# Attention into a mixture of experts: thresholds, row constant and first low part of k on VectorE, no early units, new order

### What is the reference?

```python
# q, k, v: (4, 8, 576, 64); tau = 0.02
scores = scale * q @ k.transpose(0, 1, 3, 2)            # scale = 1/8
thresh = max(scores, -1, keepdims=True) - tau
scores = where(scores >= thresh, scores, -1e9)
attn = exp(scores - max(scores, -1, keepdims=True))
attn = attn / (sum(attn, -1, keepdims=True) + 1e-09)
x = (attn @ v) laid out as (2304, 512)
# domain_probs: (2304, 4); w1: (4, 512, 1024); w2: (4, 1024, 512)
p = domain_probs / (sum(domain_probs, -1, keepdims=True) + 1e-09)
out = 0
for e in range(4):
    out += p[:, e:e + 1] * (relu(x @ w1[e]) @ w2[e])
```

### What does the change do?

The threshold of a unit (one value in each of 128 rows) is computed by VectorE and not by ScalarE. The small constant is added to the row's sum by VectorE, directly ahead of its reciprocal, and not by GpSimd. The low part of the first k is computed by VectorE (`k_lo_dve`), those of all later ones still by GpSimd. EARLY goes from 3 to 0, so all units of the second chunk are done among the experts, with the one score tile `s_ps`. All constants of the order are other ones, and the model that makes it has new durations for `thr`, `rec` and `k_lo_dve` and another rule between steps that land at the same time.

```diff
--- before.py
+++ after.py
@@ -42,7 +42,7 @@
           (3, 3, 0, 576, (0, 384, 0, 384)))
 PT_COLS = 768
 DVE_FROM = (len(CHUNKS) - 1) * E * PIECES
-EARLY = 3
+EARLY = 0
 
 
 class Pair:
@@ -209,13 +209,13 @@
 
 
 
-ALONE = dict(load=-4.8, q_hi=8.39, q_lo=12.4, k_hi=0.51, k_lo=-8.08, v_hi=8.36, v_lo=-1.65, max=9.17, thr=11.83,
-             exp=7.51, mask=6.84, eps=8.04, rec=0.42, norm=20.48, tr=-2.41, phi=5.82, plo=7.84, pv=13.77, xo=17.62,
-             xs=10.27, x_hi=4.88, x_lo=7.99)
-AMONG = dict(load=-9.57, q_hi=1.94, q_lo=1.96, k_hi=-3.03, k_lo=-7.62, v_hi=-2.41, v_lo=5.96, max=-1.29, thr=-1.0,
-             exp=8.31, mask=2.72, eps=1.37, rec=6.04, norm=-1.68, tr=10.24, phi=7.34, plo=7.7, pv=12.16, xo=6.29,
-             xs=15.65, x_hi=9.79, x_lo=9.94)
-PLAN = dict(first=-1.79, period=2.89, experts=16.98, end=13.3, weights=31.7, weight=8.16, prob=21.1)
+ALONE = dict(load=-9.58, q_hi=6.24, q_lo=16.9, k_hi=3.19, k_lo=-5.05, v_hi=7.8, v_lo=-7.05, max=7.48, thr=16.58,
+             exp=9.73, mask=14.89, eps=11.82, rec=0.41, norm=25.81, tr=-3.84, phi=12.87, plo=8.73, pv=18.85,
+             xo=23.42, xs=7.11, x_hi=0.71, x_lo=7.48)
+AMONG = dict(load=-9.73, q_hi=2.13, q_lo=6.73, k_hi=-6.56, k_lo=-8.85, v_hi=-5.72, v_lo=7.39, max=-2.85, thr=-2.6,
+             exp=8.58, mask=2.91, eps=-2.89, rec=7.65, norm=-1.63, tr=10.81, phi=8.04, plo=-0.34, pv=12.11, xo=4.75,
+             xs=15.23, x_hi=9.65, x_lo=8.74)
+PLAN = dict(first=3.59, period=2.76, experts=17.92, end=13.35, weights=35.63, weight=8.82, prob=19.0)
 
 
 def halves_of(u):
@@ -248,7 +248,7 @@
     def unit(t, u, at):
         pair = UNIT_PAIR[u]
         add(t, "s", u)
-        for name in ("max", "thr", "exp", "mask", "eps", "rec", "norm"):
+        for name in ("max", "thr", "exp", "mask", "rec", "norm"):
             add(t + at[name], name, u)
         for half in halves_of(u):
             for name in ("tr", "phi") if pair.solid else ("tr", "phi", "plo"):
@@ -262,7 +262,7 @@
                 add(t + at["load"] + 0.1, "q_load", turn)
                 add(t + at["load"] + 4, "v32_load" if pair.solid else "v_load", turn)
                 for name in ("k_hi", "k_lo", "q_hi", "q_lo") + (() if pair.solid else ("v_hi", "v_lo")):
-                    add(t + at[name], name, turn)
+                    add(t + at[name], k_low(turn) if name == "k_lo" else name, turn)
         for part in pair.parts:
             if part.unit == u:
                 for name in ("pv", "xo", "xs"):
@@ -323,14 +323,14 @@
 
 
 ENGINE = dict(q_load="SP", k_load="SP", v_load="SP", v32_load="SP", w_load="SP", store="SP",
-              k_lo="POOL", v_lo="POOL", eps="POOL", norm="POOL", x_lo="POOL", wlo="POOL",
+              k_lo="POOL", k_lo_dve="DVE", v_lo="POOL", norm="POOL", x_lo="POOL", wlo="POOL",
               s="PE", tr="PE", pv="PE", pv32="PE", up="PE", down="PE",
-              q_hi="ACT", k_hi="ACT", v_hi="ACT", thr="ACT", exp="ACT", phi="ACT", xo="ACT", x_hi="ACT", hhi="ACT", whi="ACT",
-              q_lo="DVE", max="DVE", mask="DVE", rec="DVE", plo="DVE", xs="DVE", x_lo32="DVE", hlo="DVE", acc="DVE", wlo_dve="DVE", prob="DVE")
+              q_hi="ACT", k_hi="ACT", v_hi="ACT", exp="ACT", phi="ACT", xo="ACT", x_hi="ACT", hhi="ACT", whi="ACT",
+              q_lo="DVE", max="DVE", mask="DVE", rec="DVE", thr="DVE", plo="DVE", xs="DVE", x_lo32="DVE", hlo="DVE", acc="DVE", wlo_dve="DVE", prob="DVE")
 TAKES = dict(q_load=1.2, k_load=1.2, v_load=1.2, v32_load=1.2, w_load=0.6, store=0.6,
-             k_lo=1.45, v_lo=0.9, thr=0.22, eps=0.22, norm=1.1, wlo=1.32,
+             k_lo=1.45, k_lo_dve=0.75, v_lo=0.9, thr=0.18, norm=1.1, wlo=1.32,
              pv32=1.1, down=1.37, k_hi=0.68, v_hi=0.47, exp=0.75, whi=0.63,
-             max=0.76, mask=0.9, rec=0.17, acc=0.76, wlo_dve=0.93, prob=3.6)
+             max=0.76, mask=0.9, rec=0.4, acc=0.76, wlo_dve=0.93, prob=3.6)
 
 TURNS_TAKE = dict(tr=(0.8, 0.25, 0.53), phi=(0.6, 0.28, 0.71), plo=(0.69, 0.29, 0.98))
 LANDS = 2.4
@@ -367,7 +367,9 @@
 
     if name == "prob":
         return [("max", 4)]
-    if name in ("q_load", "k_load", "v_load"):
+    if name == "k_load":
+        return [(k_low(x - 1), x - 1)] if x else []
+    if name in ("q_load", "v_load"):
         return [(name[0] + "_lo", x - 1)] if x else []
     if name == "v32_load":
         return [("pv32", last_unit(x - 2))] if x >= 2 else []
@@ -381,11 +383,11 @@
         return [(name[0] + "_load", x)] + ([("s", last_unit(x - 2))] if x >= 2 else [])
     if name == "v_hi":
         return [("v_load", x)] + ([("pv", PARTS[PARTS_TO[x - 2] - 1])] if PARTS_TO[x - 2] else [])
-    if name in ("q_lo", "k_lo", "v_lo"):
+    if name in ("q_lo", "k_lo", "k_lo_dve", "v_lo"):
         return [(name[0] + "_hi", x)]
     if name == "s":
         turns = [turn for turn, _ in operands(x)]
-        return ([(lo, turn) for turn in turns for lo in ("q_lo", "k_lo")]
+        return ([(lo, turn) for turn in turns for lo in ("q_lo", k_low(turn))]
                 + ([("mask", slot_before(x))] if slot_before(x) >= 0 else []))
     if name == "exp":
         return [("max", x)] + ([whole("tr", p_before(x))] if p_before(x) is not None else [])
@@ -401,8 +403,8 @@
         return [("tr", x, half)] + ([("pv", PARTS[parts_before(x) - 1])] if parts_before(x) else [])
     if name == "plo":
         return [("phi", x, half)]
-    if name in ("max", "thr", "eps", "rec", "norm"):
-        return [(dict(max="s", thr="max", eps="mask", rec="eps", norm="rec")[name], x)]
+    if name in ("max", "thr", "rec", "norm"):
+        return [(dict(max="s", thr="max", rec="mask", norm="rec")[name], x)]
     if name == "pv":
         return [whole("plo", x.unit), ("v_lo", x.turn),
                 ("xs", PARTS[x.index - 2]) if x.index >= 2 else x_low(PAIRS[SOLID_PAIRS - 2 + x.index])]
@@ -442,6 +444,11 @@
     return [("acc", x)]
 
 
+def k_low(turn):
+
+    return "k_lo" if turn else "k_lo_dve"
+
+
 def low(m):
     return ("wlo_dve" if lo_on_dve(m) else "wlo", m)
 
@@ -507,7 +514,7 @@
                 order.append((name, step[1:]))
                 landing.append((free[engine] + (LANDS if engine == "SP" else PASSES), len(order), step))
         now = min([landed[0] for landed in landing] + [t for t in free.values() if t > now])
-        for landed in sorted(landed for landed in landing if landed[0] <= now):
+        for landed in sorted((landed for landed in landing if landed[0] <= now), key=lambda landed: landed[:2]):
             landing.remove(landed)
             release(landed[2])
     return order
@@ -729,10 +736,6 @@
                     pool.wait_ge(s_vhi, turn - TURNS32 + 1)
                     gp.tensor_tensor(v_hl[turn % 2][:, :, other_rows(turn)], v_raw[:],
                                      v_hl[turn % 2][:, :, main_rows(turn)], ALU.subtract).then_inc(s_vlo, 1)
-                elif name == "eps":
-                    u, = x
-                    pool.wait_ge(s_mask, u + 1)
-                    gp.tensor_scalar(col(total, u), col(total, u), 1.0, EPS, ALU.mult, ALU.add).then_inc(s_eps, 1)
                 elif name == "norm":
                     u, = x
                     pool.wait_ge(s_rec, u + 1)
@@ -893,10 +896,6 @@
                     if PARTS_TO[turn - 2]:
                         act.wait_ge(s_pv, PARTS_TO[turn - 2])
                     run(v_hl[turn % 2][:, :, main_rows(turn)], v_raw[:], copy).then_inc(s_vhi, 1)
-                elif name == "thr":
-                    u, = x
-                    act.wait_ge(s_max, u + 1)
-                    run(col(thr, u), col(neg_m, u), ACT.Identity, bias=tau_col[:, 2:3], scale=-1.0).then_inc(s_thr, 1)
                 elif name == "exp":
                     u, = x
                     act.wait_ge(s_max, u + 1)
@@ -972,6 +971,10 @@
                     lo = q_hl[turn % 2][HD:P, q_cols(turn)]
                     ve.scalar_tensor_tensor(out=lo, in0=q_raw[HD:P, 0:n], scalar=tau_col[HD:P, 3:4],
                                             in1=lo.bitcast(F32), op0=ALU.mult, op1=ALU.subtract).then_inc(s_qlo, 1)
+                elif name == "k_lo_dve":
+                    turn, = x
+                    dve.wait_ge(s_khi, turn + 1)
+                    ve.tensor_tensor(k_ll[turn % 2][:], k_raw[:], k_hh[turn % 2][:], ALU.subtract).then_inc(s_klo, 1)
                 elif name == "prob":
                     dve.wait_ge(s_dp_ld, 16)
                     ve.tensor_reduce(dp_sum, dp_in, AX.X, ALU.add).then_inc(s_dp, 1)
@@ -986,6 +989,11 @@
                     u, = x
                     dve.wait_ge(s_s, u + 1)
                     ve.tensor_reduce(col(neg_m, u), s_slot(u), AX.XY, ALU.max, negate=True).then_inc(s_max, 1)
+                elif name == "thr":
+                    u, = x
+                    dve.wait_ge(s_max, u + 1)
+                    ve.tensor_scalar(col(thr, u), col(neg_m, u), -1.0, tau_col[:, 2:3], ALU.mult, ALU.add
+                                     ).then_inc(s_thr, 1)
                 elif name == "mask":
                     u, = x
```

(2 more changed lines are left out.)

### What does the profiler show before the change?

One profiled execution on the slowest core, in us unless ns is written; L12 is line 12 of the kernel. 1 busy time (PEld: TensorE's weight loads), 2 busy tenths in 40 slices (PEclk: granted clock), 3 DMA queues, 4 the chain that ended last, 5 costly groups with the idle time before them and its releaser, 6 DMA issues.

```text
span 1094.4 us, 17024 instructions
## 1 busy us (share of the span) xinstructions
PE 1063.5 (97%) x5752; PEld 932.3 (85%) x5752; DVE 630.8 (58%) x1216; ACT 587.4 (54%) x1137; POOL 661.6 (60%) x804
## 2 busy tenths in 40 slices
PE   5799999999999999999999999999999999999998
PEld 4798898999888888888898999998888888888887
DVE  5877686767758777777666767762122133343331
ACT  6786576757766647567465667554233242241330
POOL 6776677777886949668387878765454352222220
PEclk9999999999999999999999999999999999999999
DMA  5543343444543423323343434224242244233311
GB/s 152 147 127 98 104 137 117 121 135 142 160 138 108 131 82 105 112 70 121 98 135 104 116 112 136 77 89 133 85 127 87 68 112 148 87 106 96 106 58 38
DMA packets 96788, 121.08 MB, mean 111 GB/s; under 512 B 41152, under 2 KB 45248, under 8 KB 96704
## 3 DMA queue, kind: packets, MB, share of 16 engines
q1 hardware_dynamic: 96400, 119.68, 37.0%
q10 hardware_dynamic: 304, 0.33, 0.1%
HBM read 115.25 MB, written 4.72 MB: 110 GB/s over the span
## 4 chain that ended last, share of the span: by engine, by line
PE 83%; POOL 6%; DVE 4%; ACT 2%; issue 2%; DMA 2%; SPq 1%; ACTq 0%; DVEq 0%
PE e_ps L860 12%; PE e_ps L862 12%; PE e_ps L861 12%; PE e_ps L847 10%; PE e_ps L845 10%; PE e_ps L846 10%; PE t_ps L791 5%; PE s_ps L779 3%; PE x_ps L818 3%; PE s_ps L780 3%; POOL w_lo L757 3%; PE x_ps L820 2%; DVE q_hl L973 1%; DMA stage<-w 1%; POOL p L745 1%
## 5 line engine op out<-in xcount | busy, mean ns | idle before, releaser
L757 POOL TENSOR_TENSOR w_lo<-stage,w_hi 128x512 fp32r<-128x512 f32 x272 | 356.0, 1317 | 244.1 <-ACT w_hi L951 241.0
L951 ACT ACTIVATE w_hi<-stage 128x512 fp32r<-128x512 f32 x320 | 194.0, 625 | 174.3 <-PE e_ps L862 115.4
L845 PE MATMUL e_ps<-x_hi,w_hi 128*128 128x512 f32 (+1 forms) x640 | 240.5, 376 | 0.0
L847 PE MATMUL e_ps<-x_hi,w_lo 128*128 128x512 f32 (+1 forms) x640 | 236.4, 369 | 0.0
L846 PE MATMUL e_ps<-x_lo,w_hi 128*128 128x512 f32 (+1 forms) x640 | 236.1, 369 | 0.0
L860 PE MATMUL e_ps<-w_hi,h_hi 128*128 128x512 f32 x576 | 229.8, 399 | 0.0
L862 PE MATMUL e_ps<-w_hi,h_lo 128*128 128x512 f32 x576 | 225.0, 391 | 0.0
L861 PE MATMUL e_ps<-w_lo,h_hi 128*128 128x512 f32 x576 | 224.7, 390 | 0.0
L1032 DVE SCALAR_TENSOR_TENSOR h_lo<-e_ps,h_hi 128x512 fp32r<-128x512 f32 (+1 forms) x160 | 101.9, 637 | 136.1 <-ACT h_hi L941 135.0
L941 ACT ACTIVATE h_hi<-e_ps 128x512 fp32r<-128x512 f32 (+1 forms) x160 | 88.3, 552 | 107.3 <-PE e_ps L847 106.9
L847 PEld LDWEIGHTS e_ps<-x_hi,w_lo 128*128 128x128 f32 x640 | 120.5, 188 | 15.4
(11 more groups left out here) (63 smaller groups left out, 1482.8 us busy)
## 6 DMA issues: line engine op xcount, KB each, us to landing
stage<-w SPq DMA_DIRECT2D x320, 256.0 KB, 2.9
k_raw<-kT SPq DMA_DIRECT2D x94, 144.0 KB, 2.8
v_raw<-v SPq DMA_DIRECT2D x40, 128.0 KB, 2.2
out<-acc SPq DMA_DIRECT2D x18, 256.0 KB, 2.0
q_raw<-qT SPq DMA_DIRECT2D x32, 144.0 KB, 3.0
q_raw<-qT SPq DMA_DIRECT2D x16, 96.0 KB, 2.6
v_raw<-v SPq DMA_DIRECT2D x80, 16.0 KB, 2.2
q_raw<-qT SPq DMA_DIRECT2D x16, 80.0 KB, 2.3
```

The costliest lines, as they stand in the source:

```text
L757: gp.tensor_tensor(w_lo[:, m % RING, :], stage[:, m % STAGES, :], w_hi[:, m % RING, :], ALU.subtract).then_inc(s_wl, 1)
L845: mm(ps[:, 0:n], w_hi[:, piece, tile], x_hi[:, k, cols], start=k == 0, stop=False)
L847: op = mm(ps[:, 0:n], w_lo[:, piece, tile], x_hi[:, k, cols], start=False, stop=k == KT - 1)
L951: run(w_hi[:, m % RING, :], stage[:, m % STAGES, :], copy).then_inc(s_wh, 1)
```

### What were the times without the change?

| | |
|---|---|
| median of 3 runs | 1097.27 us (1097.25 to 1097.64) |
| the profiled execution's own time, and its span | 1096.14 us, 1094.4 us |
| TensorE matmuls (PE), busy | 1063.5 us, 97% |
| TensorE weight loads (PEld), busy | 932.3 us, 85% |
| VectorE (DVE), busy | 630.8 us, 58% |
| ScalarE (ACT), busy | 587.4 us, 54% |
| GpSimd (POOL), busy | 661.6 us, 60% |
| share of the chain that ended last | PE 83%, POOL 6%, DVE 4%, ACT 2%, issue 2%, DMA 2% |
| TensorE's wait before its first matmul | 8.4 us |
| first expert matmul starts | 88.24 us |

### Did it help?

Run time went down by 0.58%.

The changed kernel takes 1091.15 us (median of 5, 1088.70 to 1092.38) against 1097.27 us before (five executions, 1095.25 to 1098.15); the ratio is 0.9942, with a 95% interval of 0.9928 to 0.9956. By the ratio that is 6.4 us less, between 4.8 and 7.9 us; the two medians differ by 6.1 us. Run once more beside the experiments, the same kernel took 1092.01 us, ratio 0.9950 (0.9939 to 0.9962).

The account below looks back on a forecast made before the run. TensorE, busy 1063.5 of 1094.4 us, was taken to bound nearly everything, leaving 31 us idle to win from. Terms 0.6 + 0.5 + 2 = 3.1 us took 1097.3 to 1094.2 us, range 1088.5 to 1099.5.

Parts of the forecast that it names:

- the start: Before the first matmul: low parts of k and q in line on VectorE, k first, end about 0.6 us earlier.
- the shorter chain of a unit: Each attention unit's chain: ScalarE loses a 0.29 us threshold, GpSimd the 0.19 us constant; counted as 0.5 us of gain.
- the passage from attention alone to the experts: Without early units experts start sooner, though the last unit's chain has less beside it; 2 us of gain counted.
- a draw for VectorE: First 24 units: VectorE gains about 8 us of tiny operations and loses waits of 4.5 and 4.4 us.
- The fear that a fuller VectorE would hold back maxima and masks: While attention is alone, VectorE fuller by 8 us delays these; with a worse passage, about 1101 us; slower had chance 0.26.
- The shift should be worth nothing: Among the experts TensorE is full and VectorE has room, so the shift was to gain nothing there.
- the granted clock of 0.76: At the passage, just behind TensorE's 1.52 us wait for GpSimd's scaling; about 1.2 us was said to be lost there.

### Why was the prediction right in sign and only half the size?

The prediction was 1094.2 us, 3.1 us less than before, of three terms: 0.6 us at the start, 0.5 us by the shorter chain of a unit, 2 us at the passage from attention alone to the experts. The kernel took 1091.15 us, 6.1 us less by the medians (and 1092.01 us when run once more). The sign and the range (1088.5 to 1099.5 us) were right. The mechanism was right for one term and half right for another, and the sum left out what most of the gain hangs on, so that the total came near is partly luck.

The main cause is the order of steps as a whole, made from constants that fit the engines on which the operations now are, and that fit no early units. No part gained anything alone: the three operations on VectorE in the old order took 1097.40 us (ratio 0.9998), the new engines with the old constants and early units 1100.05 us, the new constants without early units on the old engines 1103.51 us, and all together 1091 to 1092 us. What the fit gives is less idle time of TensorE. Between two executions with one stretch at 1.2 GHz each (spans 1094.4 and 1090.0 us), TensorE was busy 73.06 us of the first 93 us instead of 69.95 us, which is 3.1 of the 4.4 us, and its waits from 93 to 740 us sum to 3.4 us instead of 4.5 us. In the first 93 us its waits for GpSimd's scaling fell from 3.7 to 1.1 us, those for masks from 5.8 to 4.6 us, and 2.2 us for a later low part of q went, while those for ScalarE's copies of transposes grew from 2.9 to 6.2 us. Which of the constants brings this wasn't separated.

The start, 0.6 us forecast by doing the low parts of k and q in line on VectorE: the mechanism was right, the size was 0.4 us. With the low part of k on VectorE (0.76 us) and q's low part free of GpSimd beside it (0.62 us, not 1.28), the first matmul came at 7.82 instead of 8.42 us. Of these 0.6 us the high part of k gave 0.2, since it began at 5.36 and not 5.58 us; in the second execution that was profiled it began at 5.55 us, and the first matmul came at 8.01 us. The Trainium skill (GPSIMD Engine Reference, 1. Specifications) says that GpSimd shares its SBUF interfaces with VectorE and contends with instructions that have two SBUF inputs; the trace agrees, 1.28 us beside a working GpSimd and 0.62 us beside an idle one. The same page (4.1 Engine selection) puts GpSimd at about twice VectorE's time for two inputs; here it is 1.40 to 0.76 us.

The chain of a unit, forecast as a draw for VectorE and 0.5 us for a shorter chain: the load was right. VectorE was busy 75.45 us of the first 93 us instead of 67.39 us, 8.1 us more where 8 was forecast (though 0.3 us times 24 units is 7.2; the two operations took 0.21 and 0.15 us). The fear that a fuller VectorE would hold back maxima and masks found no support: the changed kernel without the row constant took 1091.44 us, and with the thresholds back on ScalarE 1092.56 us. But "0.5 us for the shorter chain" has nothing that shows it. The old order with the operations moved won nothing, and in its profile even the 0.5 us won at the first matmul was gone again before the experts. What the move does is permit another order: with the row constant put back on GpSimd at the changed kernel's order, the time was 1123.44 us, because VectorE stood 117 times before a reciprocal, 107.7 us in all.

The passage, forecast as 2 us of gain by dropping the early units: the gain at the passage was there, but not the sum. In the kernel before, dropping the early units alone gave TensorE 1.8 us more busy time up to 93 us and took 3.0 us from it between 93 and 320 us, where the three units came back and waits for the only score tile rose from 1.0 to 4.2 us; the kernel took 1100.16 us. "The shift should be worth nothing" among the experts was the wrong clause. With the new constants, dropping the same units was worth 5.6 us (1097.64 to 1092.01 us, by the ratios 5.4). The same edit had both signs, by the order around it. And the 1.2 us that the prediction set down for the granted clock of 0.76 mostly weren't saved: in nine of ten executions of the changed kernel the mean granted clock was below full again, and in the one of them that was profiled a stretch at 1.2 GHz stands at about 34 us instead of 88 us.

How much of the gain is one lucky order stays partly open. Rounding the new constants to halves took 1095.48 us, which leaves less than half of it; moving them by 0.2 us took 1093.34 us, not parted from the changed kernel by its interval. Nor was it tried to fit constants anew to the old engines without early units, so it isn't shown that the moves are needed for 1091 us, only that these constants need them; and the new engines with the old constants and no early units weren't run, so the share of the constants and that of the early units on these engines are known in one order of steps alone (1100.05 us, with the new constants 1097.64 us, without early units as well 1092.01 us).

### What carries over to other kernels?

Where one engine is 97% busy and the others run fixed orders beside it, the worth of moving a small operation can't be read from its duration. Here moving three of them was worth nothing in the old order, and moving one of them back without making the order again cost 31 us. Judge an engine change together with an order made again for it, and time the parts alone before telling which one paid; remove a wait at one place only after asking where its work goes, and count that place too.

A tiny operation on another engine between two steps of one in-order engine can make that engine stand until the other has come to it. Whether this costs anything depends on what stands behind it: 31.8 us of such waits cost nothing that could be measured in the old order, 107.7 us of them went with 31 us lost in the new one. Read such waits from the trace, and then the waits of the full engine, before moving the operation.

### What did the hardware show that was not expected?

One and the same program showed two courses of the clock. An execution without a stretch at 1.2 GHz had a span of 1086.7 us; one with a stretch of about 3.4 us near 34 us, behind 8 us in which TensorE had been busy for 4.53 us, had 1090.0 us. At half the clock such a stretch should cost about 1.7 us (half of 3.4, an estimate); the two spans differ by 3.3 us. The same matmuls, laid side by side, show where: 1.1 us was lost before the fall, of it 0.6 us in a longer wait for ScalarE's copy of a transpose (2.09 against 1.51 us); the delay grew to 2.7 us within the stretch, 1.6 us more, which agrees with the estimate; 0.4 us of it was made up behind it; and 0.7 us more came at 61 us with another longer wait for ScalarE (1.03 against 0.30 us). So the stretch cost about half of the difference. Executions at full clock weren't always the faster ones either: with the constants rounded the one at full clock took 1093.94 us and one below it 1093.37 us.
